# An xLSTM layer with two feed-forward layers: order of loads, masks and scans in the attention stage

## What was changed

- SyncE loads the rows of `k` and `v` (`kr`, `vr`) into three buffers instead of two, those of pair 2 ahead of the turned w_out, and the output gates of batch 1 right behind its first half.
- The turned w_out is loaded, multiplied and turned in contiguous halves of its columns.
- The denominators of batch 0 are stored from ScalarE's queue, behind the copy that makes them; both reciprocals and all spreads of batch 0 now come before the store of pair 4.
- GpSimd masks pair j+1 before it scales the values of pair j+2.
- VectorE clamps before it scans the states. The decays that TensorE spreads for the queries go to banks 3 and 4, no longer 3 and 5, with other waits; the third cast of a pair comes before the updates.
- All three output gates of batch 0 are applied by VectorE, two of them in the loop; some filler matmuls move.

```diff
@@ -43,7 +43,7 @@
 EARLY = 6
 E1_PARTS, E2_PARTS = 16 * KT, 16 * 2
 CONSTS = 18
-WARM = 32
+WARM = 36
 ROUTE_AT = (3, 5)
 ROUTE = F1 // 8
 
@@ -202,8 +202,8 @@
 
         att = Region(lay.at)
         kq = [att.place(f"kq{u}", [P, 2, S], F32) for u in range(3)]
-        kr = [att.place(f"kr{u}", [P, 2 * NC, D], F32) for u in range(2)]
-        vr = [att.place(f"vr{u}", [P, 2 * NC, D], F32) for u in range(2)]
+        kr = [att.place(f"kr{u}", [P, 2 * NC, D], F32) for u in range(3)]
+        vr = [att.place(f"vr{u}", [P, 2 * NC, D], F32) for u in range(3)]
         v1 = [att.place(f"v1{u}", [P, 2 * NC, V1], F32) for u in range(3)]
         qd = [att.place(f"qd{u}", [P, S], F32) for u in range(2)]
         d_w = [att.place(f"d_w{u}", [P, 2, S], F32) for u in range(2)]
@@ -327,7 +327,7 @@
         q_zeroed = [sem("q_zeroed_dve"), sem("q_zeroed_act")]
         zero_ready = sem("zero_ready")
         kq_loaded = [sem(f"kq_loaded{u}") for u in range(3)]
-        rows_loaded = [sem(f"rows_loaded{u}") for u in range(2)]
+        rows_loaded = [sem(f"rows_loaded{u}") for u in range(3)]
         pair_free, result_seen = sem("pair_free"), sem("result_seen")
         v1_ready, column_ready, scores_ready = sem("v1_ready"), sem("column_ready"), sem("scores_ready")
         qd_done, kw_done, p_done = sem("qd_done"), sem("kw_done"), sem("p_done")
@@ -429,10 +429,10 @@
                     sp.dma_start(kq[j % 3][HALF * h:HALF * h + D, :, :], kq_t[2 * j + h].rearrange("d (k t) -> d k t", k=2)).then_inc(kq_loaded[j % 3], 16)
 
             def load_rows(j):
-                u = j % 2
-                if j >= 2:
-                    sp.wait_ge(kw_done, 2 * j - 2)
-                    sp.wait_ge(v1_ready, j - 1)
+                u = j % 3
+                if j >= 3:
+                    sp.wait_ge(kw_done, 2 * j - 4)
+                    sp.wait_ge(v1_ready, j - 2)
                 sp.dma_start(kr[u][:, :, :], k_rows[j].rearrange("p (c d) -> p c d", d=D)).then_inc(rows_loaded[u], 16)
                 sp.dma_start(vr[u][:, :, :], v_rows[j].rearrange("p (c d) -> p c d", d=D)).then_inc(rows_loaded[u], 16)
 
@@ -440,7 +440,7 @@
 
                 u, b = j % 2, 2 * j // H
                 sp.wait_ge(num_done, j + 1)
-                for h in range(2):
+                for h in range(2 if b else 0):
                     at = 16 * (2 * j + h - H * b)
                     sp.dma_start(den[at:at + 16, b, :], stage[u][HALF * h + D:HALF * h + V1, :].rearrange("o (p n) -> o p n", n=NQ)).then_inc(den_stored[u], 16)
                 for h in range(2):
@@ -480,9 +480,10 @@
 
             def load_route_half(r):
 
-                for rows, k in ((P, slice(0, 2)), (REM, slice(2, 3))):
-                    half = lambda t: t.rearrange("p (k j n) -> p k j n", k=KT, j=4)[0:rows, k, :, r * ROUTE:(r + 1) * ROUTE].rearrange("p k j n -> p (k j) n")
-                    sp.dma_start(half(wout_t[:, :, :].rearrange("p k n -> p (k n)")), half(w_out_t)).then_inc(wt_loaded[r], 16)
+                cols = slice(r * F1 // 2, (r + 1) * F1 // 2)
+                whole = w_out_t.rearrange("p (k n) -> p k n", k=KT)
+                sp.dma_start(wout_t[:, 0:2, cols], whole[:, 0:2, cols]).then_inc(wt_loaded[r], 16)
+                sp.dma_start(wout_t[0:REM, 2, cols], whole[0:REM, 2, cols]).then_inc(wt_loaded[r], 16)
 
             sp.dma_start(g_f[:, :], gates[0]).then_inc(gates_loaded, 16)
             for k in range(KT):
@@ -495,6 +496,7 @@
             load_rows(1)
             sp.wait_ge(q_zeroed[1], 2)
             load_kq(2)
+            load_rows(2)
             sp.wait_ge(wroute_zeroed, 1)
             sp.dma_start(wroute[:, 0:2, 0:2 * E], route_w[:, 0:2, :]).then_inc(route_w_loaded, 16)
             sp.dma_start(wroute[0:REM, 2, 0:2 * E], route_w[0:REM, 2, :]).then_inc(route_w_loaded, 16)
@@ -523,38 +525,37 @@
                     half_loads(b, i, u)
 
             load_route_half(0)
-            load_rows(2)
+            sp.dma_start(og[1][:, :, :], o_t[1]).then_inc(og_second, 16)
             load_kq(3)
             load_rows(3)
             load_kq(4)
             load_rows(4)
+            load_route_half(1)
             store_pair(0)
-            load_route_half(1)
+            load_rows(5)
             load_kq(5)
-            load_rows(5)
             store_pair(1)
+            load_rows(6)
             load_kq(6)
-            load_rows(6)
-            store_pair(2)
-            load_kq(7)
-            load_rows(7)
-            store_pair(3)
             for u in range(2):
                 load_in(u, u)
                 load_out(u, u)
+            store_pair(2)
+            load_rows(7)
+            load_kq(7)
+            store_pair(3)
             store_normaliser(0, 0, EARLY, 1, rden_early)
+            store_normaliser(0, EARLY, H, 2, rden_stored)
+            sp.wait_ge(rden_early, 16)
+            for piece in spreads(0, EARLY):
+                spread(0, piece, rb_first if piece[0] == 0 else rb_early)
+            sp.wait_ge(rden_stored, 16)
+            for piece in spreads(EARLY, H):
+                spread(0, piece, rb_loaded)
             sp.wait_ge(w_route_done, 1)
             for u in range(2):
                 load_route(u, u)
-            sp.dma_start(og[1][:, :, :], o_t[1]).then_inc(og_second, 16)
-            sp.wait_ge(rden_early, 16)
-            for piece in spreads(0, EARLY):
-                spread(0, piece, rb_first if piece[0] == 0 else rb_early)
             store_pair(4)
-            store_normaliser(0, EARLY, H, 2, rden_stored)
-            sp.wait_ge(rden_stored, 16)
-            for piece in spreads(EARLY, H):
-                spread(0, piece, rb_loaded)
             store_pair(5)
             store_pair(6)
             store_pair(7)
@@ -692,8 +693,8 @@
 
             def inputs(j):
 
-                u = j % 2
-                pool.wait_ge(rows_loaded[u], 32 * (j // 2) + 32)
+                u = j % 3
+                pool.wait_ge(rows_loaded[u], 32 * (j // 3) + 32)
                 if j >= 3:
                     pool.wait_ge(pv_done, j - 2)
                 gate = istab_t[:, 2 * j:2 * j + 2, :].rearrange("p h c -> p (h c)")
@@ -703,13 +704,13 @@
             def keys(j):
 
                 u = j % 2
-                pool.wait_ge(rows_loaded[u], 32 * (j // 2) + 32)
+                pool.wait_ge(rows_loaded[j % 3], 32 * (j // 3) + 32)
                 if j >= 2:
                     pool.wait_ge(update_ready, 2 * j - 2)
                 for h in range(2):
                     pool.wait_ge(decay_done, 2 * j + h + 1)
                     ends = d_w[u][:, h, :].rearrange("p (c t) -> p c t", t=P)[:, 0:NC - 1, P - 1]
-                    pool.tensor_tensor(kw[u][:, h * NC:h * NC + NC - 1, :], kr[u][:, h * NC:h * NC + NC - 1, :],
+                    pool.tensor_tensor(kw[u][:, h * NC:h * NC + NC - 1, :], kr[j % 3][:, h * NC:h * NC + NC - 1, :],
                                        ends.unsqueeze(2).to_broadcast([P, NC - 1, D]), ALU.mult).then_inc(kw_done, 1)
 
             def mask(j):
...
@@ -758,15 +759,13 @@
             mask(0)
             keys(1)
             for j in range(PAIRS - 1):
+                mask(j + 1)
                 if j + 2 < PAIRS:
                     inputs(j + 2)
-                mask(j + 1)
-                if j + 2 < PAIRS:
                     keys(j + 2)
                 if j == 5:
                     split_in(0, 0)
                     pool.wait_ge(win_split, 2)
-            output_gate(0, 1)
 
 
             def split_out(f, u, more=True):
@@ -928,6 +927,11 @@
                     wait_stored(act, j - 2)
                     wait_den(act, j - 2)
                 nc.scalar.copy(stage[u][:, :], banks(6, 2, S)).then_inc(num_done, 1)
+                if 2 * j < H:
+                    act.wait_ge(num_done, j + 1)
+                    for h in range(2):
+                        at = 16 * (2 * j + h)
+                        act.dma_start(den[at:at + 16, 0, :], stage[u][HALF * h + D:HALF * h + V1, :].rearrange("o (p n) -> o p n", n=NQ)).then_inc(den_stored[u], 16)
 
             def high_part(b, k):
                 act.wait_ge(y_done, KT * b + k + 1)
@@ -957,7 +961,7 @@
 
             def turned_half(r):
 
-                to = w_route[:, :, :].rearrange("p (j m) r -> p m j r", j=4)[:, 2 * r:2 * r + 2, :, :]
+                to = w_route[:, r * FT // 2:(r + 1) * FT // 2, :].rearrange("p (j m) r -> p m j r", j=4)
                 nc.scalar.copy(to, ps[:, 7, ROUTE:2 * ROUTE].rearrange("p (m j r) -> p m j r", m=2, j=4)[:, :, :, 0:2 * E]).then_inc(w_route_done, 1)
 
             def iteration(j):
@@ -1192,9 +1196,8 @@
                     dve.wait_ge(state_done, j - 1)
                 else:
                     dve.wait_ge(carry_zeroed, 2)
-                ends = ps[:, 3, :].rearrange("p (c t) -> p c t", t=P)[:, 1:4, P - 1]
-                dve.tensor_copy(carry[u][:, :, 1:4], ends.unsqueeze(1).to_broadcast([P, V1, 3]))
```

(58 more changed lines are left out.)

## What the kernel has to compute

```python
for t in range(S):                       # layer 1, for each batch and head
    m_new = maximum(f[t] + m, i[t])
    f_stab, i_stab = exp(f[t] + m - m_new), exp(i[t] - m_new)
    C = f_stab * C + i_stab * outer(v[t], k[t])
    n = f_stab * n + i_stab * k[t]
    y[t] = sigmoid(o[t]) * (C @ q[t]) / maximum(abs(n @ q[t]), 1.0)
    m = m_new
h = x @ w_in                             # layer 2; x is (B*S, H*D)
x = (maximum(h, 0) + log1p(exp(-abs(h)))) @ w_out
logits = x @ w_gate                      # layer 3
e = argmax(logits)
out = softmax(logits)[e] * sigmoid(x @ w_output_gate)[e] * (maximum(x @ w1[e], 0) @ w2[e])
```

## Where the time went without the edit

| | before |
|---|---|
| median of 3 runs | 409.87 us |
| the profiled execution, its own time | 411.74 us |
| its span in the profile | 410.0 us |
| TensorE busy (share of the span) | 388.5 us (95%) |
| VectorE busy | 273.7 us (67%) |
| ScalarE busy | 235.6 us (57%) |
| GpSimd busy | 193.0 us (47%) |
| granted TensorE clock, mean | 0.984 |

### Profiler output for the unedited kernel

One profiled execution on the slowest core, in us unless ns is written; L12 is line 12 of the kernel. 1 busy time (PEld: TensorE's weight loads), 2 busy tenths in 40 slices (PEclk: granted clock), 3 DMA queues, 4 the chain that ended last, 5 costly groups with the idle time before them and its releaser, 6 DMA issues.

```text
span 410.0 us, 9654 instructions
## 1 busy us (share of the span) xinstructions
PE 388.5 (95%) x2793; PEld 362.6 (88%) x2794; DVE 273.7 (67%) x576; ACT 235.6 (57%) x443; POOL 193.0 (47%) x232
## 2 busy tenths in 40 slices
PE   6998999689999999999999999999999999999883
PEld 6887888589999999999999999987799898999773
DVE  6965577767765678676885788688547856326741
ACT  7865667555455565464554675395256856525840
POOL 6237454344655766424433446012633783622581
PEclk9998999799999999999999999999999999999998
DMA  8975877326233222225357367731517994821110
GB/s 227 232 237 183 220 204 244 126 87 189 74 110 110 81 66 73 72 65 176 108 152 223 108 174 211 253 136 47 199 37 284 331 339 165 311 71 35 31 35 14
DMA packets 32997, 61.94 MB, mean 151 GB/s; under 512 B 9198, under 2 KB 23537, under 8 KB 32834
## 3 DMA queue, kind: packets, MB, share of 16 engines
q1 hardware_dynamic: 31090, 56.05, 45.0%
q0 software_dynamic: 1808, 5.31, 4.0%
q10 hardware_dynamic: 64, 0.15, 0.1%
HBM read 54.64 MB, written 5.85 MB: 148 GB/s over the span
## 4 chain that ended last, share of the span: by engine, by line
PE 68%; DMA 7%; SPq 6%; issue 6%; DVE 5%; POOL 4%; ACT 3%; DVEq 1%; ACTq 0%; POOLq 0%
PE ps L1831 6%; PE ps L1833 6%; PE ps L1832 6%; DMA vr<-v_rows 5%; PE ps L1795 5%; PE ps L1797 5%; PE ps L1796 5%; PE ps L2009 4%; PE ps L2011 4%; PE ps L2010 4%; PE ps L1942 3%; PE ps L1944 3%; PE ps L1943 3%; PE ps L1989 3%; PE ps L1800 2%
## 5 line engine op out<-in xcount | busy, mean ns | idle before, releaser
L999 ACT ACTIVATE soft<-ps 128x384 f32<-128x384 f32 x64 | 31.5, 493 | 68.7 <-PE ps L1800 67.0
L747 POOL TENSOR_TENSOR win_lo<-win_raw,win_hi 128x256 fp32r<-128x256 f32 x32 | 24.3, 759 | 85.7 <-DVE win_hi L1301 84.7
L1316 DVE SCALAR_TENSOR_TENSOR gsum<-ps,soft 128x384 f32<-128x384 f32 x64 | 35.6, 557 | 41.2 <-ACT soft L1007 40.9
L1831 PE MATMUL ps<-wout_hi,ghi 128*128 128x336 f32 x192 | 61.0, 318 | 0.1
L1833 PE MATMUL ps<-wout_hi,glo 128*128 128x336 f32 x192 | 60.7, 316 | 0.0
L1832 PE MATMUL ps<-wout_lo,ghi 128*128 128x336 f32 x192 | 60.7, 316 | 0.0
L1795 PE MATMUL ps<-xhi,win_hi 128*128 128x384 f32 x124 | 42.4, 342 | 1.6 <-DVE gsum L1316 1.2
L1797 PE MATMUL ps<-xhi,win_lo 128*128 128x384 f32 x124 | 41.9, 338 | 0.0
L1796 PE MATMUL ps<-xlo,win_hi 128*128 128x384 f32 x124 | 41.9, 338 | 0.0
L2009 PE MATMUL ps<-split,hthi 128*128 (+1 forms) x120 | 38.3, 320 | 2.7 <-DVE htlo L1487 2.7
L2011 PE MATMUL ps<-split,htlo 128*128 (+1 forms) x120 | 37.1, 309 | 0.0
(11 more groups left out here) (276 smaller groups left out, 1002.9 us busy)
## 6 DMA issues: line engine op xcount, KB each, us to landing
e1raw<-w_e SPq DMA_DIRECT2D x24, 512.0 KB, 4.8
e2raw<-w_e SPq DMA_DIRECT2D x16, 640.0 KB, 5.8
win_raw<-w_in SPq DMA_DIRECT2D x32, 192.0 KB, 2.7
wout_raw<-w_out SPq DMA_DIRECT2D x32, 160.0 KB, 2.1
kq<-kq_t SPq DMA_DIRECT2D x16, 240.0 KB
wout_t<-w_out_t SPq DMA_DIRECT2D x2, 1024.0 KB, 10.1
kr<-k_rows SPq DMA_DIRECT2D x8, 240.0 KB, 7.1
vr<-v_rows SPq DMA_DIRECT2D x8, 240.0 KB, 9.5
```

The lines of the kernel that those rows point to most:

```text
L1316: dve.scalar_tensor_tensor(half(gsum, hf), ps[:, hf, 0:S // 2], 0.0, half(soft, hf), ALU.max, ALU.add).then_inc(g_done, 1)
L1831: pe.matmul(o, ghi[u][:, cols], wout_hi[u][:, :], start=opens, stop=False, skip_group_check=True)
```

## A guess before measuring

TensorE, nearly without pause in the attention stage except for two waits, was taken to bound it. The sum was 409.9 - 3.2 - 0.5 + 1.0 = 407.2 us; 407.0 us was forecast, within 403.5 to 410.5.

## Measured

Run time went up by 0.71%.

The changed kernel took 414.67 us (median of 20 runs, 410.0 to 420.71), beside 410.4 us (407.78 to 414.9, 20 runs) for the kernel before on the same chip: 1.0071 times, 95% interval 1.0038 to 1.0103, so 0.7% slower. The forecast was 407.0 us, 403.5 to 410.5. The profiled execution took 417.65 us, 3 us over the median, so its waits may be larger than those of a typical one.

The account below looks back on a forecast made before the run.

Parts of the forecast that it names:

- The mid pairs are bound by TensorE's own work: Attention stage, middle pairs: TensorE's own work sets their time, so clamping early brings nothing there.
- From there TensorE runs the same products as before: After the attention stage, about the first 84 us: the diff leaves TensorE's products as they were.
- The gain of masking first: Around 31 us: TensorE's 1.55 us wait, 1.28 of slow products and about 0.4 on update products go, 3.2 us.
- This wait should stay, moved earlier; at most the 0.56 goes: TensorE's 3.18 us wait at 75.61 us for ScalarE's copy stays; at most 0.56 us, for pair 4's store, goes.
- ScalarE's issues and the later casts: Denominator stores issued by ScalarE in four pairs and later first casts cost 0.1 to 0.3 us per pair, about 1.
- The strongest case for slower: Early batch 1 gates delay pair 3's rows; the 31 us wait returns one pair later: 4 us more, 411.5 us.
- The rival: Same case as the strongest for slower, 411.5 us; no chance of its own given, slower by over 2% got 0.02.

## Afterwards

### Why the prediction was wrong

It forecast 407.0 us, 0.7% faster; the kernel became 0.7% slower.

*The main cause.* The change put one load and one store of SyncE's queue in a worse place. It moved 1.15 MB of batch 1 gates ahead of the rows of pair 3, and what stands behind them landed late: the store of pair 0 took 16.05 us to land, so that ScalarE waited 5.07 us for the buffer and TensorE 3.03 us. It put the store of pair 4, which had stood behind the routing weights, the gates and seven spreads, behind both reciprocals and all twelve spreads, so that this store ends layer 1 as soon as TensorE loses less ahead of it. With the gates loaded late alone the kernel took 414.59 us (1.006 times the kernel before), with pair 4's store early alone 414.84 us (1.004); neither can be told from the changed kernel (1.0071). With both it took 409.11 us, 0.996 times, and layer 2 ran at 82.98 us instead of 91.25 us. So it is shown that these two together carry the loss. How it is split between them is not: the intervals of the single edits are too wide.

*How the early gates make a store late.* In the changed kernel and in five variants with the gates early the loads of `k` rows between 24 and 45 us landed in 12.1 to 14.4 us (medians), in three with the gates late in 6.3 to 9.9 us, in the kernel before in 5.4 us. ScalarE waited 3.05 to 8.25 us for the store of pair 0 in five of these six traces with early gates (not with the second half of w_out put behind that store as the only edit), and 0, 1.51 and 2.38 us with the gates late, of which TensorE saw at most 0.34 us. Why bytes ahead in the queue delay a store by this much, no run takes apart.

*"The mid pairs are bound by TensorE's own work": the step that failed.* The sum had two costs in the mid pairs at nothing: a buffer that is not yet empty, and VectorE's wait for denominators. From pair 2 to pair 3 the changed kernel took 12.40 us and the one with both edits 8.17 us, so the late store of pair 0 cost 4.2 us, 3.03 of it waiting and the rest in slower products behind it (2.78 us for what takes 1.64 us). From pair 4 to pair 5 it took 12.46 us, and 8.16 us with pair 3's reciprocals taken late as well: 4.3 us, of which 2.44 us is TensorE's wait for VectorE, which now needs the denominators of pair 3 before it goes on with pair 6, and the rest slower products again. With both edits that wait was 1.4 us, the granted clock stayed at 1.00 behind it, and taking it away as well changed nothing in the medians (409.78 beside 409.11 us). The two are larger together (8.5 us) than the 3.2 us that the sum had as gain, in an execution that was 3 us over the median. The only cost in the sum was 1.0 us.

*"From there TensorE runs the same products as before": the products are the same, the waits are not.* TensorE waited 1.32 us at 109.57 us for GpSimd's part of w_in, where the kernel before had no wait. With both edits 1.1 us of it was left. Its cause is open.

*The gain of masking first: right.* The prediction took 3.2 us for the wait of 1.55 us at 31 us and the slow products behind it. From pair 0 to pair 2 TensorE took 16.24 us before (23.84 to 40.08) and 13.19 us after (24.34 to 37.53): 3.05 us. In the kernel before, with masking first alone, 2.1 us of it reached layer 2, and the time was 0.9964 (0.9914 to 1.0014) times that of before. That is as much as the changed kernel reaches with both edits (0.996), so the rest of the change brought nothing that can be measured.

*"This wait should stay, moved earlier; at most the 0.56 goes": hidden, and not sound.* The prediction split the 3.18 us wait ahead of the last pair into ScalarE's own work and 0.56 us for the store of pair 4, named the spreads ahead of that store, and gave its move no price. In the changed kernel the wait was 1.85 us, ScalarE's own work alone, but only since ScalarE came to its copy 6.5 us later than before, when the store had landed. Where less was lost ahead of it, the store counted: with the second half of w_out behind pair 0's store ScalarE waited 2.63 us for it and TensorE 4.58 us, with the gates late 0.77 and 2.72 us, with the reciprocals of pair 3 late 4.58 and 6.53 us. With pair 4's store early TensorE's wait was 1.85 us.

*ScalarE's issues and the later casts: right in size, by another cause.* The prediction took 0.1 to 0.3 us for each pair. An undisturbed pair takes 6.60 us in the changed kernel (pair 1 to pair 2) and 6.47 us with masking first alone: 0.13 us. But from pair 5 to pair 6, where ScalarE issues no denominator stores, it is 6.30 us with both edits and 6.18 us with masking first alone, the same 0.12 us. So the issues, 1.15 to 1.25 us of ScalarE for each pair, seem to cost TensorE nothing; which of the other changes does was not tested.

*The arithmetic.* The terms give 407.2 us, and 407.0 us was forecast. The strongest case for slower, the sum and 4 us more, gives 411.2 us and not 411.5 us.

*The rival: the right culprit, by another way.* That case was that the early gates would make the rows of pair 3 late. The gates did cost, and the rows did land late, but TensorE never waited for them; it was a buffer not yet emptied by its store.

*Stores from another engine's queue.* The Trainium skill, in DMA: Bandwidth & Descriptors, section Issuing engines are not separate DMA queues, says that DMAs of ScalarE and SyncE end on the same 16 engines and interleave, and that a second issuing engine saves only issue time. The trace agrees: the denominators issued between 45 and 62 us landed in 4.6 to 8.4 us from SyncE's queue before and in 5.5 to 7.4 us from ScalarE's after, so a queue of their own did not bring them out of the traffic.

### What to carry to other kernels

A load moved to the front is not free because its own reader is glad of it: look for the stores that empty buffers in the same stretch, and for the engine that waits to fill them again. In a queue that one engine issues in order, price every move by what now stands ahead of the store on the critical path. And where two waits stand one behind the other, putting one right may show nothing in the time: read from the trace where the gain is waited away, and take both away together.

### What the runs showed that was not expected

- The same store of pair 0 (two DMAs of 120 KB, from tile to tile on the core) landed 16.05 us after its issue in one kernel, 15.50 and 19.3 us in others that differ from it only behind that store, while the mean busy share of the DMA engines was about 0.9 (30 to 45 us). So how late it lands differs from execution to execution, with the same queue ahead of it. The changed kernel's runs spread over 10.7 us (410.0 to 420.71), those of the kernel before over 7.1 us.
- A wait of TensorE can cost more than itself: behind the wait of 3.03 us, at 47.22 us, the 24 router products took 2.78 us, where the same ones took 1.64 us in a kernel without that wait. The granted clock was 0.79 from 47 to 55 us, 0.73 from 60 to 70 us and 1.00 in the undisturbed stretches, which is a mean over the levels of 1.2 and 2.4 GHz. It does not always do so: with both edits TensorE waited 1.37 us and 1.85 us, and the granted clock was 1.00 from 24 to 85 us.
